# The rests of one expert's weights: four whole pieces on GpSimd, or fourteen parts on VectorE

### What does this kernel compute?

```python
attn_out = _attn_ref(q, k, v, f_logit)      # gated linear attention: batch 4, 8 heads, 768 steps, head size 48
x = attn_out.transpose(0, 2, 1, 3).reshape(3072, 384)
h = x @ w_in                                # 384 x 2048
x = np.maximum(0.01 * h, h) @ w_out         # 2048 x 384
logits = x @ w_gate                         # 8 experts; each takes 384 tokens, largest logits first
for e in range(8):                          # assigned: the greedy choice over all sorted logits
    mask = assigned == e
    out[mask] = np.maximum(x[mask] @ w1[e], 0.0) @ w2[e]      # 384 x 1024, 1024 x 384
```

### What was edited?

VectorE no longer subtracts expert 0's pieces in 14 parts spread over the tiles from 41 on. GpSimd makes each piece's rest in one instruction, with the function that it already uses for the other seven experts, at that piece's place in the order between its stores.

```diff
@@ down_order
-                if n >= FIRST_PIECE and (n - FIRST_PIECE) % 2 == 1 and n < FIRST_PIECE + 32:
-                    yield "piece_rest", (n - FIRST_PIECE) // 8, (n - FIRST_PIECE) % 8 // 2
@@ gpsimd
-            for t in range(NB - 1):
-                for s in range(ST):
-                    store_rows(pool, t, s)
+            for what, *a in down_order():
+                if what == "round_piece":
+                    expert_rest(0, *a, 0)
+                elif what == "x2" and a[0] < NB - 1:
+                    for s in range(ST):
+                        store_rows(pool, *a, s)
@@ vector
-            def piece_rest(n, k):
-                place, _, tiles = expert_piece(0, n)
-                if k >= tiles:
-                    return
-                dve.wait_ge(ew_hi_done, n + 1)
-                last = nc.vector.tensor_tensor(place(w_lo, 0)[:, k, :],
-                                               w_raw[:, n % 2].rearrange("p (k f) -> p k f", k=tiles)[:, k, :],
-                                               place(w_hi, 0)[:, k, :].bitcast(F32), ALU.subtract)
-                if k == tiles - 1:
-                    last.then_inc(ew_lo_done, 1)
@@ vector, down_order
-                elif what == "piece_rest":
-                    piece_rest(*a)
```

### What does the profiler show before the change?

The page is one execution under the profiler, slowest core; times in us unless marked ns, Lnnn a source line. Parts: engine busy times, 40 slices in busy tenths (PEclk is TensorE's granted clock), DMA queues, the critical chain, the costliest instruction groups (busy, mean ns, idle before and its releaser), DMA issues.

```text
span 885.7 us, 16826 instructions
## 1 busy us (share of the span) xinstructions
PE 844.6 (95%) x6389; PEld 751.5 (85%) x6389; DVE 491.0 (55%) x1270; ACT 372.6 (42%) x826; POOL 227.3 (26%) x226
## 2 busy tenths in 40 slices
PE   6879999999999999999999999999999999999995
PEld 5667787877777777888999988999999999999995
DVE  8356766666666764454788888878822222122220
ACT  5354455544554543453233433323314444444431
POOL 5810000000000000121000000000015777777741
PEclk9969999999999999999999999999999999999998
DMA  7843444443444331655364454434333455455510
GB/s 219 228 123 117 131 131 139 130 137 120 139 139 130 117 126 72 230 192 175 108 205 117 145 169 120 130 110 134 100 107 116 144 178 175 138 185 160 169 55 27
DMA packets 59977, 123.69 MB, mean 140 GB/s; under 512 B 8337, under 2 KB 37393, under 8 KB 59905
## 3 DMA queue, kind: packets, MB, share of 16 engines
q1 hardware_dynamic: 44928, 75.82, 29.8%
q0 software_dynamic: 10368, 41.89, 13.0%
q10 hardware_dynamic: 4608, 5.02, 2.0%
HBM read 83.37 MB, written 34.60 MB: 133 GB/s over the span
## 4 chain that ended last, share of the span: by engine, by line
PE 82%; DVE 5%; DMA 3%; ACT 3%; ACTq 2%; issue 2%; SPq 1%; POOL 0%; DVEq 0%; POOLq 0%
PE ps_h L1435 15%; PE ps_h L1437 12%; PE ps_h L1436 12%; PE ps_heads L1380 4%; PE ps_heads L1435 4%; PE ps_heads L1437 3%; PE ps_heads L1436 3%; PE ps_u L1435 3%; ACTq L871 2%; PE ps_gate L1435 2%; PE ps_gate L1484 2%; PE ps_u L1437 2%; PE ps_u L1436 2%; PE ps_gate L1437 2%; PE ps_gate L1436 2%; PE ps_k L1553 2%
## 5 line engine op out<-in xcount | busy, mean ns | idle before, releaser
L1435 PE MATMUL ps_h<-x_hi,w_hi 128*128 128x384 f32 x576 | 206.8, 359 | 9.5 <-DVE x_lo L1088 8.9
L1436 PE MATMUL ps_h<-x_lo,w_hi 128*128 128x384 f32 x576 | 194.1, 337 | 0.0
L1437 PE MATMUL ps_h<-x_hi,w_lo 128*128 128x384 f32 x576 | 194.1, 337 | 0.0
L1435 PEld LDWEIGHTS ps_h<-x_hi,w_hi 128*128 128x128 f32 x576 | 108.8, 189 | 42.4 <-issue 25.6
L1093 DVE TENSOR_TENSOR w_raw<-ps_h,w_raw 128x384 f32<-128x384 f32 x128 | 71.2, 556 | 121.9 <-ACT w_raw L890 121.5
L919 ACT ACTIVATE g_hi<-qk 128x384 fp32r<-128x384 f32 x128 | 67.2, 526 | 155.6 <-PE ps_h L1437 81.1
L718 POOL DMA_DIRECT2D g_kept<-w_raw x64 | 34.7, 542 | 330.6 <-DVE w_raw L1093 330.6
L890 ACT ACTIVATE w_raw<-ps_h 128x384 f32<-128x384 f32 x128 | 62.5, 488 | 116.3 <-PE ps_h L1437 116.1
L1436 PEld LDWEIGHTS ps_h<-x_lo,w_hi 128*128 128x128 f32 x576 | 109.2, 190 | 0.0
L1437 PEld LDWEIGHTS ps_h<-x_hi,w_lo 128*128 128x128 f32 x576 | 108.9, 189 | 0.0
L764 POOL TENSOR_TENSOR w_lo<-w_raw,w_hi 128x1536 fp32r<-128x1536 f32 x28 | 97.9, 3510 | 38.1 <-ACT w_hi L963 37.8
(11 more groups left out here) (218 smaller groups left out, 1692.6 us busy)
## 6 DMA issues: line engine op xcount, KB each, us to landing
g_kept<-w_raw POOLq DMA_DIRECT2D x64, 384.0 KB, 2.9
qk<-g_kept SPq DMA_DIRECT2D x64, 384.0 KB, 3.3
w_raw<-w SPq DMA_DIRECT2D x32, 768.0 KB, 4.6
qk<-qkf SPq DMA_DIRECT2D x64, 144.0 KB, 2.9
vals<-v SPq DMA_DIRECT2D x32, 144.0 KB, 3.9
qk<-qkf SPq DMA_DIRECT2D x60, 72.0 KB, 2.3
x_rows<-cum_rel POOLq DMA_DIRECT2D x21, 192.0 KB, 4.2
xT<-y_pair ACTq DMA_DIRECT2D x48, 72.0 KB, 3.5
```

What stands on the lines that cost most here:

```text
L1435: nc.tensor.matmul(to, a_hi, b_hi, start=start, stop=False)
L1436: nc.tensor.matmul(to, a_hi, b_lo, start=False, stop=False)
L1437: last = nc.tensor.matmul(to, a_lo, b_hi, start=False, stop=stop)
```

### What were the times without the change?

| what | value |
|---|---|
| time, median of 3 | 888.02 us (887.14 to 889.07) |
| the profiled execution, its span | 887.44 us, 885.7 us |
| busy: PE, PEld, DVE, ACT, POOL | 95%, 85%, 55%, 42%, 26% |
| chain that ended last, share of PE | 82% |
| PE's waits for DVE, 494 to 556 us | 3.2 us for L1223 (flags of the counts), 0.4 us for L1217 |
| DVE, L1180 (`compare`), per threshold | three instructions: 559, 420, 287 ns |
| DVE, L1113 (`g_lo` of a tile), per tile | 557 ns |

### Faster or slower?

The edit cost 1.0% of the run time.

The changed kernel took 898.92 us, median of four runs (895.44 to 900.07), beside 887.58 us for four runs of the kernel before: a ratio of 1.0102, 95% interval 1.0068 to 1.0137. It is slower. (A ratio comes from the single runs and is not the quotient of the two medians, which is 1.0128 here.) In a second set of runs the changed kernel took 903.07 us beside 889.07 (ratio 1.0165, 1.0124 to 1.0206). Its median moved by 4 us, that of the kernel before by 1.5 us; what the traces show of this is in the experiments.

A forecast was written before the change was run, and what follows sets the result against it. TensorE was taken to set the pace, with VectorE close behind. Added idle of 8 to 12 us less 3.6 returned gave 4.5 to 8.5, taken as 5.5: 893.5 us, 889 to 897.5 in 8 of 10 cases.

The forecast's parts named there:

- Relief: From 494 to 558 us, 14 parts (8.5 us) leave VectorE, giving back at best TensorE's 3.6 us of idle time.
- The hold: Each GpSimd piece holds VectorE's work on two SBUF operands for about 3.2 us, 13 us in four.
- What the holds cost TensorE: With under 1 us of slack between counts, each hold idles TensorE 2 to 3 us: 8 to 12 us added.
- its lower half: Of the net 4.5 to 8.5 us, 5.5 us was taken because some holds fall where VectorE is ahead.
- the sum: In the down stage, 8 to 12 us of added TensorE idle less 3.6 us returned: net 4.5 to 8.5 us.
- The size of the whole: Whole kernel: 5.5 us slower, 893.5 us, 889 to 897.5 in 8 of 10 cases; chance of slower 0.77.
- The strongest way to the other side: VectorE, rid of 8.5 us, is well ahead, so slack absorbs the holds: 885 us; chance of faster 0.10.
- nearly all of VectorE's work is held: Nearly all VectorE does beside the down product reads two SBUF operands, so each piece holds it about 3.2 us.

### Why was the prediction right in its direction and its mechanism, and what it left out?

The main cause: each of the four GpSimd subtractions of 3.5 us, which read SBUF, holds the next VectorE instruction with two SBUF operands until it ends. TensorE then waits for a routing step of VectorE (the steps by which VectorE and TensorE exchange counts). Its idle time in the second layer's stage rose from 3.6 to 8.5 us in the profiles, and part of what follows the waits runs at TensorE's lower clock. With the four subtractions replaced by memsets of 2.8 us per piece, which only write, the kernel took 885.63 us beside 889.42 for the kernel before, about as with the subtractions left out (884.89; both are 0.9959 of the time before).

- Relief, forecast at 3.6 us at best. Right: with the rests left out, the time from the first to the last fill of the routing fell from 176.7 to 173.1 us.
- The hold, forecast at 3.2 us per piece from a multiply in the opening that waited for GpSimd. Right in kind and near in size: a mask product begun 0.07 us after GpSimd's piece took 3.48 us instead of 0.26. The four holds were 2.8, 3.2, 3.3 and 2.2 us, 11.5 in all where 13 was forecast.
- What the holds cost TensorE, forecast at 8 to 12 us. They measured about 8: 8.5 us of idle time against 0.5 with the rests left out. Less the 3.6 us of before, the idle time grew by 5.0 us net, and the forecast took 5.5. This term was right in size, but not for the reason given for its lower half, that some holds would fall where VectorE is ahead: all four reached TensorE, with gaps of 1.6, 3.1, 1.8 and 2.1 us.
- The step that was missing: the sum counted only waiting, and took TensorE to go on at full speed after it. In the first profile of the changed kernel the fourth gap was followed by two slices of 4 us at 0.50 and 0.70 of the clock, and the stage was 8.2 us longer instead of 5.0. In a second execution all four gaps were followed by such slices, and the stage was 13.9 us longer with the same waits. Filling the same waits with needless matmuls, on the same chip, brought 903.07 us down to 894.82; on another chip the filled kernel took 1.0093 of the time before, hardly less than the changed kernel's first 1.0102. So the lower clock is worth about 3 us in one execution and 9 in another. That it also sets the medians apart, 1.0% and then 1.7%, is likely and not shown for each run.
- The size of the whole. By the ratios the changed kernel takes 897.1 us on the scale of the 888.02 before, at the upper end of the range of 889 to 897.5, and in the second set 902.7, above it; by plain medians the first is 898.92 us beside 887.58, also above. The forecast was 5.5 us more, the measured figures are 9.1 to 14.7. That the first figure lies inside the range is luck: the range left room for longer waits, and what came was a lower clock.
- The strongest way to the other side, that TensorE's slack would absorb the holds because VectorE had less to do, did not come about. Even with each piece moved to tiles where only counts follow each other, TensorE waited 1.4 to 2.0 us per piece, and the kernel took 1.0054 of the time before.
- That nearly all of VectorE's work is held was read too simply. Instructions with a PSUM operand ran through: 0.25 us for the threshold step beside the first piece. And a `tensor_scalar` on SBUF alone is held even by a memset, 1.24 us instead of 0.30.

What the change meant to remove, TensorE's 3.6 us of waits, did not come from VectorE's load as such but from a collision of its parts with the routing's choice and fill: all 3.6 us lay between 514 and 522 and between 546 and 554 us, behind the second and the fourth piece, whose parts fall there. With the same 14 parts on VectorE, started at tiles 23, 38, 53 and 69 instead of 40, 48, 56 and 64, TensorE's waits fell from 4.0 to 0.4 us and the kernel took 0.9919 and 0.9936 of the time before.

### What carries over to other kernels?

Before moving elementwise work from VectorE to GpSimd, look in the trace for a place where both ran: if a two-operand VectorE instruction there ends with GpSimd's, the move takes up to GpSimd's duration out of VectorE's time, here 2.2 to 3.3 us of the 3.5 for what VectorE does itself in 1.75 to 2.2. If VectorE's work disturbs a chain of short exchanges, first move it to where the chain has slack; that was worth 0.6 to 0.8% here where the change of engine lost 1.0 to 1.7%. And count a gap in TensorE's work twice, as waiting and as a chance of a stretch at the lower clock behind it.

### What did the runs show of the hardware that I had not expected?

- Idle gaps of TensorE of 1.6 to 3.1 us were followed by its lower clock in some executions and not in others: none of the first three gaps in one profile of the changed kernel, all four in another, with equal waits. The kernel with whole pieces on VectorE, with gaps of at most 1.7 us, had a slice of 4 us at 0.60 of the clock behind the last; gaps of up to 2.0 us in the kernel with the pieces at tiles 23, 38, 53 and 69 had none.
- VectorE's `tensor_scalar` of 128x33 in SBUF waited once for a GpSimd memset (1.24 us instead of 0.30), while `tensor_tensor` with two SBUF operands did not (1.10 us for three, as always).
- One VectorE subtraction of 128x1536 took 1.75 us, the same work in four parts of 384 columns 4 x 0.55 = 2.20 us.
- GpSimd instructions that follow each other let one VectorE instruction in between in most cases (1.33 and 1.21 us), but an addition of 0.36 us was twice held over two of them, for 2.97 and 2.20 us.
- The hold goes both ways: the GpSimd subtraction at 20.35 us in the opening took 1.59 us, where that line's median is 1.00; it had begun within a VectorE multiply of two SBUF operands that ran from 19.79 to 21.09.
